# Splitting weights in a gated recurrence and two-layer MLP kernel: who copies the high parts of slices 4 to 15

**Profile.** How to read it: one execution, slowest core, us unless ns; L and a number is a source line. 1 busy time by engine, 2 the same in 40 slices (tenths; PEclk the granted TensorE clock), 3 DMA queues, 4 the chain that set the end, 5 groups by cost and what they waited for, 6 DMA issues and landing times.

```text
span 891.9 us, 16948 instructions
## 1 busy us (share of the span) xinstructions
PE 871.9 (98%) x6644; PEld 726.6 (81%) x6644; DVE 537.0 (60%) x982; ACT 455.4 (51%) x882; POOL 69.2 (8%) x61
## 2 busy tenths in 40 slices
PE   7899999999999999999999999999999999999997
PEld 4788888888888888888888888888888888888886
DVE  5889976776667676644365655454555554554544
ACT  4877676666666665755677432332332332323232
POOL 3113211111111111100000100000000000000000
PEclk9999999999999999999999999999999999999999
DMA  8722222112122111500222200200200200200001
GB/s 288 254 88 81 101 76 94 50 39 98 54 86 84 66 50 40 191 1 1 89 89 71 72 1 0 71 1 1 71 1 1 72 1 0 71 1 1 36 0 38
DMA packets 23459, 54.22 MB, mean 61 GB/s; under 512 B 2384, under 2 KB 3920, under 8 KB 23376
## 3 DMA queue, kind: packets, MB, share of 16 engines
q1 hardware_dynamic: 23376, 53.09, 17.7%
HBM read 43.65 MB, written 9.44 MB: 60 GB/s over the span
## 4 chain that ended last, share of the span: by engine, by line
PE 90%; DVE 5%; issue 2%; ACT 1%; DMA 1%; POOL 0%; SPq 0%; DVEq 0%; ACTq 0%; POOLq 0%
PE h_ps L657 15%; PE y_ps L657 14%; PE y_ps L658 14%; PE h_ps L658 14%; PE y_ps L659 14%; PE h_ps L659 14%; PE att_ps L816 1%; PE att_ps L824 1%; PE att_ps L787 1%; PE att_ps L802 1%; DVE dec L1219 1%; PE att_ps L729 1%; DMA qkf_sb<-qkf 1%; DVE g_lo L1185 1%; DVE qkf_sb L1228 1%
## 5 line engine op out<-in xcount | busy, mean ns | idle before, releaser
L1185 DVE TENSOR_TENSOR g_lo<-gate,g_hi 128x512 fp32r<-128x512 f32 (+1 forms) x207 | 134.9, 652 | 303.8 <-ACT g_hi L973 303.0
L657 PE MATMUL h_ps<-x_hi,w_hi 128*128 128x512 f32 (+1 forms) x624 | 238.1, 382 | 6.3 <-DVE gate L1133 5.1
L657 PE MATMUL y_ps<-g_hi,w_hi 128*128 128x512 f32 (+1 forms) x627 | 233.4, 372 | 1.0 <-DVE y_sb L1191 1.0
L658 PE MATMUL y_ps<-g_lo,w_hi 128*128 128x512 f32 (+1 forms) x627 | 233.1, 372 | 0.0
L659 PE MATMUL y_ps<-g_hi,w_lo 128*128 128x512 f32 (+1 forms) x627 | 233.0, 372 | 0.0
L658 PE MATMUL h_ps<-x_lo,w_hi 128*128 128x512 f32 (+1 forms) x624 | 232.6, 373 | 0.0
L659 PE MATMUL h_ps<-x_hi,w_lo 128*128 128x512 f32 (+1 forms) x624 | 232.6, 373 | 0.0
L935 ACT ACTIVATE soft<-h_ps 128x512 f32<-128x512 f32 x95 | 56.8, 598 | 262.9 <-PE h_ps L659 261.8
L657 PEld LDWEIGHTS h_ps<-x_hi,w_hi 128*128 128x128 f32 x624 | 117.3, 188 | 30.8 <-issue 6.9
L657 PEld LDWEIGHTS y_ps<-g_hi,w_hi 128*128 128x128 f32 x627 | 118.1, 188 | 22.0 <-DVE y_sb L1191 1.2
L658 PEld LDWEIGHTS y_ps<-g_lo,w_hi 128*128 128x128 f32 x627 | 118.1, 188 | 20.6
(11 more groups left out here) (108 smaller groups left out, 582.5 us busy)
## 6 DMA issues: line engine op xcount, KB each, us to landing
qkf_sb<-qkf SPq DMA_DIRECT2D x24, 512.0 KB, 3.8
w_raw<-w SPq DMA_DIRECT2D x32, 384.0 KB, 5.7
v_sb<-v SPq DMA_DIRECT2D x24, 304.0 KB, 4.6
qkf_sb<-qkf SPq DMA_DIRECT2D x24, 256.0 KB, 4.0
qkf_sb<-x_mid SPq DMA_DIRECT2D x6, 768.0 KB, 5.6
out<-y_sb SPq DMA_DIRECT2D x16, 256.0 KB, 2.3
x_mid<-y_sb SPq DMA_DIRECT2D x15, 256.0 KB, 2.3
x_mid<-y_sb SPq DMA_DIRECT2D x6, 128.0 KB, 1.8
```

The source lines that it names most:

```text
L657: nc.tensor.matmul(out_ap, hi1, hi2, start=start, stop=False, skip_group_check=True)
L658: nc.tensor.matmul(out_ap, hi1, lo2, start=False, stop=False, skip_group_check=True)
L1185: nc.vector.tensor_tensor(g_lo[:, t % 2, g.columns(t)], gate[:, t % 2, 0:g.n], g_hi[:, t % 2, g.columns(t)].bitcast(F32), ALU.subtract).th ...
```

**Old kernel.**

| quantity | value |
|---|---|
| time, median of 3 runs | 893.29 us (892.99 to 893.48) |
| time of the profiled execution | 893.61 us |
| its span in the profile | 891.9 us |
| TensorE (PE) busy | 871.9 us (98%) |
| VectorE (DVE) busy | 537.0 us (60%) |
| ScalarE (ACT) busy | 455.4 us (51%) |
| GpSimd (POOL) busy | 69.2 us (8%) |
| mean granted TensorE clock | 0.999 |
| busy from 30 to 40 us (windows) | PE 7.22, DVE 9.78, ACT 8.66, POOL 2.56 us |

**Task.**

```python
def _attn_ref(q, k, v, f_logit):              # B, H, S, D = 4, 8, 768, 48
    f = 1.0 / (1.0 + np.exp(-f_logit))
    for t in range(S):
        state = f[:, :, t, :, None] * state + np.einsum('bhd,bhe->bhde', k[:, :, t], v[:, :, t])
        y[:, :, t] = np.einsum('bhd,bhde->bhe', q[:, :, t], state)
    return y

def _moe_ref(x, w_in, w_out):                 # 3072 tokens, 384 -> 2048 -> 384
    h = x @ w_in
    g = np.maximum(h, 0.0) + np.log1p(np.exp(-np.abs(h)))
    return g @ w_out

def _moe2_ref(x, w_in, w_out):                # the same sizes
    h = x @ w_in
    g = np.where(h >= 1, h, np.where(h <= -1, 0.0, (h + 1) ** 2 / 4))
    return g @ w_out
# output: _moe2_ref(_moe_ref(rows of _attn_ref))
```

**Modification.** The high parts of slices 4 to 15 of the first layer are copied by GpSimd, and ScalarE skips them. They are counted on a semaphore of their own, `whi_done_pool`, and who subtracts a slice waits for the count of the engine that copied it. In GpSimd's program the copy of a slice stands in the slot in which ScalarE had it, ahead of that slot's `prep`.

```diff
+        whi_done_pool = sem("whi_done_pool")
...
+        def pool_highs(m):
+            return EARLY <= m < FT          # 4 <= m < 16
+
+        def high_split(eng, m):
+            if pool_highs(m):
+                eng.wait_ge(whi_done_pool, m + 1 - EARLY)
+            else:
+                eng.wait_ge(whi_done, m + 1 - sum(pool_highs(i) for i in range(m)))
...
             def split_w(m):                 # GpSimd
+                if pool_highs(m):
+                    pool.wait_ge(w_in[m % RAW], 16 * (m // RAW + 1))
+                    nc.gpsimd.tensor_copy(w_hi[:, m % FT, :], w_raw[:, m % RAW, :]).then_inc(whi_done_pool, 1)
                 if pool_splits(m):
-                    pool.wait_ge(whi_done, m + 1)
+                    high_split(pool, m)
...
             def split_w(m):                 # ScalarE
+                if pool_highs(m):
+                    return
                 act.wait_ge(w_in[m % RAW], 16 * (m // RAW + 1))
...
             def split_w(m):                 # VectorE
                 if pool_splits(m):
                     return
-                dve.wait_ge(whi_done, m + 1)
+                high_split(dve, m)
```

**Outcome.** New time over old: 1.0066, so slower.

The kernel with the change took 899.15 us (median, 898.74 to 899.37), the kernel before 893.41 us beside it. The ratio is 1.0066, with a 95% interval of 1.0056 to 1.0076: 5.7 us slower. The forecast was 898.0 us.

A forecast was written before the change was run, and what follows sets the result against it. VectorE was taken to set the pace where the change acts, with losses there reaching the end. Waits for four copies 4.4 us, plus second copies 2, minus gain 1.4, made 5 us slower: 898.0 us, range 893.6 to 903.0.

The forecast's parts named there:

- The second copy: Behind the first copy on GpSimd: the next slice's copy follows at once, can hold VectorE up again; 1 to 4 us, say 2.
- What sets the pace: Where the change acts, VectorE does: busy 9.78 of 10 us from 30 to 40 us, ScalarE 8.66, TensorE 7.22.
- The gain: Twelve ScalarE copies of about 0.83 us removed, not all of which comes back: 0.5 to 2 us, say 1.4.
- the copy's place behind the product: Slices 8, 10, 12, 14: VectorE's subtraction, already delayed by GpSimd's product, must also wait for the copy behind it; 4.4 us.
- The estimate of 1.1 us for a copy: One GpSimd copy, estimated between its fills and its two-input subtraction of 768 elements (1.80 us).
- The wait for the first copy: VectorE's wait for GpSimd's copies of slices 8, 10, 12 and 14: four times 1.1, 4.4 us.
- The way to the other side: GpSimd copy well under 1 us, no VectorE hold-up, ScalarE's 9 us shorten gate chain: about 891.5 us; chance of faster 0.12.

**Why the prediction was right.**

The kernel got 5.7 us slower (899.15 us against 893.41) because VectorE, which sets the pace there, had to wait for GpSimd's copies of slices 8, 10, 12 and 14, and these stand behind a product that already kept it out. With these four copies alone on GpSimd the loss was 3.4 us. The second copy right behind each of them held VectorE up for another 0.6 us.

**What sets the pace.** The prediction said that VectorE does, from about 30 us on, and that ScalarE's freed time would bring 0.5 to 2 us. The first is right. The gain was just under the low end: with GpSimd copying slices 4 to 7 alone the time could not be told from that of the kernel before (892.85 us against 893.26), and in its trace, as in the change's, VectorE's gate of slice 3 came 0.44 us sooner after its gate of slice 0. The 1.4 us put into the sum was three times too much. VectorE also no longer waited for slice 9, worth 0.2 us; but this came as well with the even slices alone on GpSimd, where ScalarE still copied slice 9, so it belongs to VectorE's delay and not to ScalarE's relief.

**The main cause: the copy's place behind the product.** The prediction said that the copies of slices 8, 10, 12 and 14 stand behind GpSimd's product of keys or queries, and that VectorE, which the product held up already, would now wait for the copy too. This is shown. In the change VectorE, which had not sat idle there before, sat idle 1.92, 1.59, 1.92 and 1.62 us before these subtractions. With only these four copies on GpSimd the kernel lost 3.4 us; with the same four one slot earlier in GpSimd's program, ahead of that product, it lost 1.1 us. The estimate of 1.1 us for a copy was high (0.79 to 0.83 measured), but some 0.15 us come on top because the subtraction has to start anew, so a place costs 0.95 us: 3.8 in place of 4.4.

The Trainium skill (GPSIMD Engine Reference, section "Elementwise — side-by-side cycle accounting") gives about 2.6 cycles an element for `tensor_tensor` with its two inputs and 1.03 for a short body. At the 1.2 GHz that the page gives, an estimate for 768 elements is 1.66 and 0.66 us, without the start of the instruction, for which the page has no figure on GpSimd. The traces agree with it but for some 0.15 us each: 1.80 to 1.82 us for GpSimd's subtraction, 0.79 to 0.83 us for its copy.

**The second copy.** The prediction put 2 us on it, because the next slice's copy follows at once and holds VectorE up on SBUF. Right: 0.60 us in each of the four subtractions, 2.4 us. With the four second copies alone on GpSimd the loss was 0.8 us, a quarter of what holding VectorE out behind the product would cost (3.2), since VectorE was already waiting and went first. In the change it could not: it waited for the semaphore of the first copy and started within 0.1 us of that copy's end, but by then the second copy was under way. That these few hundredths decide it is an inference from the rows and was not tested by itself: in the kernel where VectorE subtracts one slot later a copy went ahead of a subtraction that had been waiting all along.

The Trainium skill (SBUF — State Buffer, section "Who interferes with whom") says that VectorE with two SBUF inputs contends with a GpSimd instruction that reads SBUF, and that the one that issues first has the shared ports for its whole instruction. The traces agree: subtractions took 1.54 us in place of 0.95 beside a copy, masks that read PSUM took the same 1.28 us for a pair beside a product, and a copy that met a subtraction took 1.55 us in place of 0.8. Who goes first when both have been waiting these rows do not settle.

**What the prediction missed.** Behind the late masks TensorE idled 2.3 us, started again at 2.4 GHz, and ran from 0.9 us later at 1.2 GHz for 3.4 us; the matmuls on the path took 0.57 us longer. With VectorE's masks ahead of the subtraction and all else as in the change, the clock stayed at 2.4 GHz in the profile, and the loss was 2.4 us in place of 5.7. Of these 3.3 us some 1.7 are the masks and the low part of x filling the wait (1.92 to 0.73 us and 1.62 to 1.14), 0.6 are the clock's, 0.3 a wait of VectorE for these matmuls that went with it, and the rest, 0.8, is open.

**The sum.** Forecast 4.4 + 2 - 1.4 = 5 us; by the rows 3.8 + 2.4 + 0.6 - 0.7 = 6.1 us up to VectorE's gate of slice 10, and 5.7 measured at the end. The result was inside the range. The wait for the first copy was put 0.6 us too high; the second copy 0.4 too low, the clock 0.6 too low (it was not there at all), and the gain 0.7 too high. That the forecast came within 1.2 us is in part luck: the copy priced too dear made up for a third of what the other three left out.

**The way to the other side** was a short copy that does not hold VectorE up while ScalarE's time shortens the gate chain. The copy was indeed short, 0.8 us, but VectorE waited for it and was held up by the next one, and ScalarE's time was worth half a microsecond.

**What to carry to other kernels.**

Before work goes to an engine that is nearly idle, look at what stands right in front of it in that engine's program: GpSimd was 8% busy, and four of the copies came right behind the product that VectorE, the pacing engine, was already waiting for. The same four copies cost 3.4 us behind that product and 1.1 us ahead of it, and putting work that reads PSUM into the wait gave back 3.3 us of the change's 5.7. Relief of an engine that does not set the pace is worth what the pacing engine waits for it, here 0.6 us at one slice, and not the 10 us of work that is moved.

**What was not expected of the hardware.**

- VectorE and GpSimd held each other up by whole instructions when both wanted SBUF. With all copies on GpSimd and the products on VectorE, VectorE's copy of 4 elements took 0.68 us in place of 0.17 beside six GpSimd copies in a row, and three scans took 1.64 us in place of 1.06 beside a single one. The delay of these short instructions beside a copy of 0.8 us was 0.5 to 0.6 us each, however short they were themselves.
- Who goes first when both wait at the end of a GpSimd instruction differed: VectorE in the kernel with only the odd slices on GpSimd, a copy in the kernel where VectorE subtracts a slot later. And a gate's low part took its usual 0.41 us right behind another VectorE instruction while a copy waited, where in the kernel with the odd slices it took 1.04 us. What decides it stays open.
- Between 20 and 80 us three traces have some 3.4 us of TensorE at half its clock, each behind its longest gap without work: 2.29 us in the change, 2.29 us in the version with ScalarE a slot ahead and the masks first, 3.35 us with all copies on GpSimd and the products on VectorE. In the first two it fell about 1 us after TensorE had started again, in the third while it was still idle. Gaps of 1.0 to 1.8 us, which nearly all traces have there, were followed by no fall.
